# Attention scores made in column groups: eight products of 128 columns a unit become 32 of 32 columns

## What was changed

The stationary operand of each score product, 128 columns of khat, is cut into four slices of 32 columns, and each slice is a product of its own that writes 32 partitions of the scores. The moving operand, 128 columns of qhat, is the same for the four. The two halves of rows alternate inside each slice.

```diff
             for pr in range(PAIRS):
-                for half in range(2):
-                    lo, hi = 64 * half, 64 * half + HD
-                    mm = pe.matmul(scores_b[half][:, P * pr:P * pr + P], khat[lo:hi, s, pr, :],
-                                   qhat[lo:hi, s, pr, :], start=True, stop=True)
+                for j in COLUMN_TILES:
+                    for half in range(2):
+                        lo, hi = 64 * half, 64 * half + HD
+                        mm = pe.matmul(scores_b[half][j, P * pr:P * pr + P], khat[lo:hi, s, pr, j],
+                                       qhat[lo:hi, s, pr, :], start=True, stop=True)
             mm.then_inc(scores_ready, 1)
```

## The program it belongs to

```python
def _attn_ref(q, k, v, alpha):                       # 4 x 8 heads, 768 positions, head size 48
    state = np.zeros((B, H, D, D)); y = np.zeros_like(q)
    for t in range(S):
        state = alpha[:, :, t, :, None] * state + np.einsum('bhd,bhe->bhde', k[:, :, t], v[:, :, t])
        y[:, :, t] = np.einsum('bhd,bhde->bhe', q[:, :, t], state)
    return y

def _moe_ref(x, w_gate, w_val, w_out, rms_g):        # 3072 tokens of 384, hidden size 1536
    xn = x / np.sqrt(np.mean(x * x, axis=-1, keepdims=True) + 1e-06) * rms_g
    g = xn @ w_gate
    return (g * (1.0 / (1.0 + np.exp(-g))) * (xn @ w_val)) @ w_out

# reference: attention, _moe_ref on its rows, then _moe2_ref: each row goes to the one expert of
# eight with the largest logit, through w1, relu and w2, and is scaled by two gates
```

## The kernel as it stood

| | |
|---|---|
| time, median of 3 | 874.14 us (873.79 to 875.96) |
| profiled execution, its own time | 873.22 us |
| its span | 871.4 us |
| TensorE busy: matmuls, weight loads | 853.6 us (98%), 824.5 us (95%) |
| VectorE, ScalarE, GpSimd busy | 527.6 us, 324.9 us, 282.2 us |
| chain that ended last, share on TensorE | 75% |
| granted clock of TensorE, mean | 0.997 |

### Its profile

How to read it: one execution, slowest core, us unless ns; L and a number is a source line. 1 busy time by engine, 2 the same in 40 slices (tenths; PEclk the granted TensorE clock), 3 DMA queues, 4 the chain that set the end, 5 groups by cost and what they waited for, 6 DMA issues and landing times.

```text
span 871.4 us, 19290 instructions
## 1 busy us (share of the span) xinstructions
PE 853.6 (98%) x8254; PEld 824.5 (95%) x8254; DVE 527.6 (61%) x1100; ACT 324.9 (37%) x567; POOL 282.2 (32%) x291
## 2 busy tenths in 40 slices
PE   7998999999999999999999999999999999999997
PEld 6798999999999999999999999999999999999997
DVE  7793728546437517607607616739877867768762
ACT  3452323223213213303313212236366656555732
POOL 2362523515305404604514412230233324232301
PEclk9999999999999999999999999999999999999999
DMA  9731212203102202202111000094667757666720
GB/s 329 276 123 52 66 46 74 85 7 92 60 1 84 83 1 75 70 23 75 56 37 38 2 1 28 1 393 148 229 260 278 286 203 301 245 269 240 315 91 23
DMA packets 24567, 110.32 MB, mean 127 GB/s; under 512 B 3528, under 2 KB 12380, under 8 KB 19618
## 3 DMA queue, kind: packets, MB, share of 16 engines
q1 hardware_dynamic: 20370, 98.06, 30.5%
q0 software_dynamic: 3968, 10.84, 3.3%
q10 hardware_dynamic: 144, 0.20, 0.1%
HBM read 99.62 MB, written 10.83 MB: 127 GB/s over the span
## 4 chain that ended last, share of the span: by engine, by line
PE 75%; DVE 5%; DMA 2%; issue 0%; SPq 0%; ACT 0%; POOL 0%; POOLq 0%
PE bank L527 28%; PE bank L1307 13%; PE bank L565 13%; PE bank L1264 9%; PE bank L1283 3%; PE bank L415 2%; DMA w_raw<-w 2%; PE bank L458 1%; PE bank L453 1%; DVE w_lo L1553 1%; PE bank L1244 1%; DVE w_lo L1559 1%; PE bank L423 1%; PE bank L444 1%; DVE eh_lo L1572 1%; PE bank L1292 1%
## 5 line engine op out<-in xcount | busy, mean ns | idle before, releaser
L527 PE MATMUL bank<-xnt_hi,wgv_hi 128*128 128x384 f32 (+1 forms) x648 | 211.8, 327 | 1.9 <-DVE xnt_lo L742 1.3
L527 PE MATMUL bank<-xnt_hi,wgv_lo 128*128 128x384 f32 (+1 forms) x648 | 205.8, 318 | 0.0
L527 PE MATMUL bank<-xnt_lo,wgv_hi 128*128 128x384 f32 (+1 forms) x648 | 205.4, 317 | 0.0
L904 POOL TENSOR_TENSOR hid_lo<-h,hid_hi 128x384 fp32r<-128x384 f32 (+1 forms) x108 | 106.1, 987 | 300.1 <-ACT hid_hi L639 300.1
L823 DVE TENSOR_TENSOR sig<-bank,sig 128x384 f32<-128x384 f32 (+1 forms) x108 | 54.7, 507 | 178.1 <-ACT sig L643 175.1
L527 PEld LDWEIGHTS bank<-xnt_hi,wgv_hi 128*128 128x128 f32 x648 | 122.4, 189 | 5.8 <-DVE xnt_lo L742 1.5
L527 PEld LDWEIGHTS bank<-xnt_lo,wgv_hi 128*128 128x128 f32 x648 | 122.6, 189 | 0.0
L527 PEld LDWEIGHTS bank<-xnt_hi,wgv_lo 128*128 128x128 f32 x648 | 122.4, 189 | 0.0
L1669 POOL DMA_INDIRECT out<-ey,row_token x31 | 42.0, 1355 | 204.9 <-DVE ey L1588 193.3
L643 ACT ACTIVATE sig<-bank 128x384 f32<-128x384 f32 (+1 forms) x108 | 49.3, 456 | 150.2 <-PE bank L527 150.1
L565 PE MATMUL bank<-wo_hi,hid_hi 128*128 128x400 f32 x288 | 100.3, 348 | 3.0 <-POOL hid_lo L904 2.9
(11 more groups left out here) (203 smaller groups left out, 1581.9 us busy)
## 6 DMA issues: line engine op xcount, KB each, us to landing
w_raw<-w SPq DMA_DIRECT2D x38, 1536.0 KB, 9.3
unit<-qka SPq DMA_DIRECT2D x22, 768.0 KB, 4.6
x_rows<-y SPq DMA_DIRECT2D x24, 192.5 KB, 2.8
vals<-v SPq DMA_DIRECT2D x24, 192.0 KB, 2.6
turned_too<-wo_turned SPq DMA_DIRECT2D x3, 576.0 KB, 7.5
landing<-wg SPq DMA_DIRECT2D x2, 768.0 KB, 9.5
landing<-wv SPq DMA_DIRECT2D x2, 768.0 KB, 9.4
land_d<-wo SPq DMA_DIRECT2D x2, 576.0 KB, 3.8
```

The source lines that it names most:

```text
L527: mm = pe.matmul(gv_bank(k)[w][:, cols], wp[:, w, k, kc, :], xp[:, h, kc, cols], start=(kc == 0 and n == 0), stop=(kc == KC - 1 and n == 2))
L904: pool.tensor_tensor(hidden(hid_lo, i)[:, k, cols], h32[:, k % 2, cols], hidden(hid_hi, i)[:, k, cols].bitcast(F32), ALU.subtract)\
```

## Expected

TensorE was taken to bound the stretch where scores are made; 0.91 us plus 0.14 us gives 1.05 against 1.09 us a unit, saving 0.7 to 1.0 us in all. Forecast 872.8 us, between 869.0 and 878.0.

## Timing with the edit

The edit cost 0.92% of the run time.

The change makes the kernel slower: 882.52 us (median of 4, 881.89 to 884.45) against 874.25 us, a ratio of 1.0092 with a 95% interval of 1.008 to 1.0104. The profiled execution took 882.41 us with a span of 880.6 us; before it was 871.4 us, so 9.2 us have to be found.

A forecast was written before the change was run, and what follows sets the result against it.

The forecast's parts named there:

- eight of the new records run side by side: Score stage: two row halves by four column groups overlap, 64 / 8 x 113 ns plus 0.14 us, 1.05 us against 1.09.
- The hoped 0.04 us a unit: Score stage: gain from 1.09 to 1.05 us a unit, 0.7 to 1.0 us in all.
- The feared way to the other side: Score stage: halves of one column group not overlapping, 1.95 us a unit, ending at about 889 to 895 us; slower: 0.22.
- the sentence that no other wait should move: Outside the score stage: no other wait changes, since the masks behind the scores start when they did.

## Looking back

### Why the prediction was wrong

It forecast 872.8 us within 869.0 to 878.0, no change that can be told; measured were 882.52 us, slower by 0.92%.

**What was right.** The prediction held that eight of the new records run side by side, two halves of rows by four column groups, so that the stage would take about 1.05 us instead of 1.09. They do: 64 records of 32 columns take 1.09 us on the chain, as the 16 of 128 did. The hoped 0.04 us a unit, 0.7 to 1.0 us in all, did not come. The feared way to the other side, halves that do not run side by side and 1.95 us a unit, did not come either.

**The step that failed** is the sentence that no other wait should move. It counted the quadrupled records by their streams alone, which overlap, and gave an instruction no price beyond its time on the engine. Each record and each weight load is an instruction that has to be fetched first, and the change adds 96 to a unit. In place of no new wait the runs showed two, of 1.52 and 2.42 us, in which TensorE had no instructions.

**The main cause** is the fetch of TensorE's instructions in the first 35 us. They come in packets of 254 records (16508 in 65 packets before, 18812 in 74 after), through the DMA engines that carry the loads at a share of 1.0 there. With 192 more instructions in units 0 and 1, TensorE comes to the end of what it holds before the next packet has landed: it stands still for 1.52 us in the middle of unit 1's scores and for 2.42 us in the middle of its values, exactly 254 records later, and goes on 2.4 us after a packet of instructions started. The 254 records between the gaps are worked off in 6.4 us (18.50 to 24.89), but the next ones can be worked only 8.8 us after the first gap's end (27.31); the difference is the second gap. Three runs bear it out from three sides. With the new products in units 0 and 1 alone the kernel took 880.89 us, 6.9 us over the 874.03 us of before, and had both gaps. With the old products and as many small ones added in these two units it took 879.88 us, and there was such a gap too, of 1.78 us, at the same record as the second; so it is the number of instructions and not their form. With all the new products, but the loads from unit 2 on held back until unit 1 was done, it took 877.01 us in its one execution; the gaps of the start were gone, though the same 254 records were worked off in some 3.4 us, and the dense layer's first product began at 25.38 us, as before (25.55), instead of 33.94.

**The lower clock about doubles the price.** At the two gaps the granted clock fell to 0.50, 1.2 GHz, for 6.8 and 3.4 us. Of the 8.39 us by which the dense layer starts late, 3.94 are the gaps; the other 4.5, by subtraction, are mostly the same work at the lower clock (12 records took 4.24 us in place of 2.86). That the gaps bring the clock down is argued and not shown: in the three profiles without a gap in the start (the kernel before, the new products from unit 2 on alone, the loads held back) it was 1.00 there, but behind four of the seven gaps of over a microsecond in the five profiles it was 1.00 too. Another 1.0 us goes at the first projection, which waits 2.7 us as it did before and then runs at 0.50 from 76 to 82 us, where before the clock was back within 4 us. That this follows from the change was not shown; it does not come of the gaps in the start, since with the new products from unit 2 on alone, which had none of them, the clock stayed down as long (67 to 74 us).

The Trainium skill, "Runtime: NRT & Kernel Launch", section Instruction fetch mechanics, says that instructions come in blocks of 16 KiB, 256 of them, and that the next is fetched while the current one runs. The trace agrees with the block: 254 records to a packet. The same section holds that the fetch is hidden, since instructions are issued more slowly than blocks come; here the measurement differs, with gaps of 1.1 to 4.4 us where many short products met busy DMA engines (shares of 0.8 to 1.0).

**What stays open.** With the new products from unit 2 on alone the kernel took 876.63 us, 2.6 us more than before, though the start was the old one. Its profiled execution had one more gap, 1.22 us at 153 us, and more and longer stretches at the lower clock than the profile of the kernel before; ten runs spread from 872.25 to 879.03 us, so which gaps a run has may differ from run to run, and how much of the 2.6 us is fetch and how much clock was not taken apart. The profile of the changed kernel itself has no gap of this kind after 35 us.

### What to carry to other kernels

Cutting a product into column groups costs instructions even where it costs no stream: before it, count the instructions of the densest stretch against the packets in which they are fetched, and look at what the DMA engines carry there. An idle stretch that ends in "issue", in the middle of a group of equal products and a fixed number of records after the last one, is likely a fetch; a packet on the instruction queue some 2.4 us before its end confirms it. It was cured for the start by holding loads back, but a gap came again behind those loads, and other products had to wait for them. What these runs show to be free of both is a start with fewer instructions in it; loads spread out were not tried.

### What the runs showed of the hardware

- Eight products of 48 rows by 32 columns run side by side without loss: 64 records in 1.09 us, as 16 records of 48 rows by 128 columns. Cutting the stationary operand brought nothing here, where the moving columns stayed the same.
- TensorE went on 2.3 to 2.5 us after the start of a packet of instructions, in all seven gaps of over a microsecond that end in "issue" in the five profiles; the packet itself took about 1 us. What grows under load is the time until it starts. With full DMA engines the next packet started 6.4 us after TensorE had gone on behind the first gap (18.50, 24.9). With nearly empty ones it started about 0.9 us after TensorE passed the same record, the 37th of the 64 scores of unit 1 (about 16.8, an estimate from 36 of 64 records in the 1.07 us from 16.25 to 17.32, and 17.7).
- In a gap of 1.52 us the granted clock fell to 0.50, 1.2 GHz, in one execution, while in and behind gaps of 1.09, 1.22, 1.78 and 1.96 us in four other kernels it stayed at 1.00. A gap's own length did not tell whether the clock would fall.
- Changing between forms of product is not free. Products of 128 rows by 32 columns put between the score products of 48 rows by 128 columns made unit 1's stage 2.86 us long (17.86 to 20.72) in place of 1.10. Less about 0.51 us for 48 records at the 10.7 ns of L445 alone, seven more changes cost 1.25 us, some 0.18 us each, an estimate; since two of the four column groups got four of every twelve added records, 0.68 us may be the better figure to take off, and then it is 0.15 us. The Trainium skill, "TensorEngine Tiling (Array Packing)", section Key Properties, says that a change of the tiling mode drains TensorE; the added time in the trace fits that, but no run here shows the drain itself.
